# Twelve matmuls of ones at the head of TensorE's program, and the gate's load moved to another queue

**Trace summary.** How to read it: one execution, slowest core, us unless ns; L and a number is a source line. 1 busy time by engine, 2 the same in 40 slices (tenths; PEclk the granted TensorE clock), 3 DMA queues, 4 the chain that set the end, 5 groups by cost and what they waited for, 6 DMA issues and landing times.

```text
span 1373.6 us, 21128 instructions
## 1 busy us (share of the span) xinstructions
PE 1356.6 (99%) x7222; PEld 1225.5 (89%) x7222; DVE 869.5 (63%) x1635; ACT 498.7 (36%) x1019; POOL 399.6 (29%) x291
## 2 busy tenths in 40 slices
PE   7999999999999999999999999999999999999999
PEld 6887999999999999999999999999999998888888
DVE  6876776556565555556566555556566578666666
ACT  6773324333333222233333222233333245343332
POOL 4232332222223332222223333222223210233320
PEclk9999999999999999999999999999999999999999
DMA  6501010000000110000000111000000110001102
GB/s 246 207 9 63 18 45 31 32 31 32 31 31 31 46 45 32 31 31 31 31 31 31 46 37 39 31 31 31 31 31 31 40 53 1 31 32 39 39 15 92
DMA packets 19089, 60.72 MB, mean 44 GB/s; under 512 B 2624, under 2 KB 3648, under 8 KB 18496
## 3 DMA queue, kind: packets, MB, share of 16 engines
q1 hardware_dynamic: 18480, 59.78, 12.6%
q10 hardware_dynamic: 528, 0.02, 0.0%
HBM read 56.64 MB, written 3.15 MB: 44 GB/s over the span
## 4 chain that ended last, share of the span: by engine, by line
PE 96%; DVE 2%; ACT 1%; issue 1%; DMA 0%; POOL 0%; ACTq 0%; DVEq 0%; POOLq 0%
PE bank L1312 15%; PE bank L1313 15%; PE bank L1314 15%; PE bank L1253 14%; PE bank L1256 14%; PE bank L1255 14%; PE bank L1384 3%; PE bank L1369 1%; PE bank L1347 1%; PE bank L1350 0%; PE bank L1204 0%; PE bank L1484 0%; PE bank L1216 0%; DVE bank L957 0%; DVE hid_lo L962 0%
## 5 line engine op out<-in xcount | busy, mean ns | idle before, releaser
L1312 PE MATMUL bank<-w_hi,hid_hi 128*128 128x512 f32 x960 | 374.4, 390 | 1.3 <-DVE hid_lo L962 1.3
L1314 PE MATMUL bank<-w_hi,hid_lo 128*128 128x512 f32 x960 | 373.8, 389 | 0.0
L1313 PE MATMUL bank<-w_lo,hid_hi 128*128 128x512 f32 x960 | 373.7, 389 | 0.0
L1040 DVE SCALAR_TENSOR_TENSOR acc<-bank,prob,acc 128x512 f32<-128x512 f32 x336 | 252.1, 750 | 177.9 <-PE bank L1314 176.2
L375 POOL TENSOR_TENSOR w_lo<-raw_up,w_hi 128x1024 fp32r<-128x1024 f32 x40 | 97.5, 2437 | 800.4 <-ACT w_hi L406 800.4
L1253 PE MATMUL bank<-xT_hi,w_hi 128*128 128x384 f32 x704 | 237.3, 337 | 3.0 <-ACT acc L577 1.2
L1255 PE MATMUL bank<-xT_lo,w_hi 128*128 128x384 f32 x704 | 236.2, 336 | 0.7 <-issue 0.7
L1256 PE MATMUL bank<-xT_hi,w_lo 128*128 128x384 f32 x704 | 236.7, 336 | 0.0
L495 ACT COPY spare<-bank 128x384 f32<-128x384 f32 x72 | 34.5, 479 | 526.9 <-PE bank L1256 526.9
L1314 PEld LDWEIGHTS bank<-w_hi,hid_lo 128*128 128x128 f32 x960 | 180.2, 188 | 37.6
L1312 PEld LDWEIGHTS bank<-w_hi,hid_hi 128*128 128x128 f32 x960 | 180.2, 188 | 37.5 <-issue 1.7
(11 more groups left out here) (128 smaller groups left out, 1585.9 us busy)
## 6 DMA issues: line engine op xcount, KB each, us to landing
raw_up<-w_up SPq DMA_DIRECT2D x40, 512.0 KB, 3.3
raw_dn<-w_down SPq DMA_DIRECT2D x40, 512.0 KB, 3.2
k_sb<-k_band SPq DMA_DIRECT2D x6, 512.0 KB, 6.9
v_sb<-v_band SPq DMA_DIRECT2D x6, 512.0 KB, 7.7
y<-acc SPq DMA_DIRECT2D x12, 256.0 KB, 2.1
q_sb<-qT SPq DMA_DIRECT2D x8, 256.0 KB, 5.0
k_sb<-k_band SPq DMA_DIRECT2D x2, 1024.0 KB, 10.7
v_sb<-v_band SPq DMA_DIRECT2D x2, 1024.0 KB, 12.7
```

The source lines that it names most:

```text
L1040: last = nc.vector.scalar_tensor_tensor(out=acc[:, i, :], in0=y, scalar=share, in1=acc[:, i, :], op0=ALU.mult, op1=ALU.add)
L1312: pe.matmul(dst, hi, w2_hi[:, j % 2, f, :], start=(f == 0), stop=False)
L1313: pe.matmul(dst, hi, w2_lo[:, j % 2, f, :], start=False, stop=False)
L1314: last = pe.matmul(dst, lo, w2_hi[:, j % 2, f, :], start=False, stop=(f == 1))
```

**Old kernel.**

| | before |
|---|---|
| time, median of 3 runs | 1375.55 us (1374.52 to 1378.08) |
| profiled execution, time | 1375.61 us |
| profiled execution, span | 1373.6 us |
| PE busy | 1356.6 us (99%) |
| DVE busy | 869.5 us (63%) |
| ACT busy | 498.7 us (36%) |
| POOL busy | 399.6 us (29%) |
| chain that ended last | PE 96%, DVE 2%, ACT 1%, issue 1% |
| first matmul of the program | 7.58 us from the span's start |

**Computes.**

```python
# q, k, v: (2, 8, 768, 64)
scores = scale * np.matmul(q, k.transpose(0, 1, 3, 2))
is_global = pos[None, :] < int(n_global)              # 8
is_local = (rel >= 0) & (rel < int(n_local))          # 96
dist = np.where(is_global & ~is_local, float(n_local), np.abs(rel).astype(np.float32))
scores = scores - slopes[:, None, None] * dist[None, :, :]
scores = np.where(is_global | is_local, scores, -1e9)
a = softmax(scores)
x = heads_to_rows(np.matmul(a, v))                    # (1536, 512)

logits = x @ w_gate                                   # w_gate (512, 8)
P = np.exp(logits - logits.max())
for _ in range(8):
    P /= P.sum(1, keepdims=True) + 1e-09
    P /= P.sum(0, keepdims=True) + 1e-09
    P *= N / E
out = sum(P[:, e:e + 1] * (np.maximum(x @ w1[e], 0) @ w2[e]) for e in range(8))   # F = 1024

h = out @ w_in                                        # (1536, 2048)
y = (h * (1 / (1 + np.exp(-1.702 * h)))) @ w_out
```

**Patch.** Two things. TensorE's program waits for `ones` and then issues twelve 128x128 float32 matmuls of `ones` by `ones` into bank 7, whose result nobody reads, before it waits for the flag. The gate's load goes from ScalarE's queue to SyncE's, behind the q, k and v of tile 0 and ahead of those of tile 1; ScalarE waits for it at the same place as before.

```diff
+        WARM = 12
...
             for part in range(len(LOADS)):
                 load(0, part)
+                if part == 0:
+                    sp.dma_start(gate_raw[:, :, :], w_gate.rearrange("(k p) e -> p k e", p=P)).then_inc(s_graw, 16)
             sp.dma_start(raw_up[:, :, :].rearrange("p k n -> p (k n)"), w_up[0, 0]).then_inc(s_rup, 16)
...
         @block.scalar
         def _(act):
-            act.dma_start(gate_raw[:, :, :], w_gate.rearrange("(k p) e -> p k e", p=P)).then_inc(s_graw, 16)
             act.wait_ge(s_graw, 16)
             nc.scalar.copy(gates[:, :, 0:E], gate_raw[:, :, :]).then_inc(s_gate, 1)
...
+            pe.wait_ge(s_ones, 1)
+            for n in range(WARM):
+                pe.matmul(bank[7][:, 0:P], ones[:, :], ones[:, :], start=True, stop=True)
             banded_pe = path(pe)
```

**Outcome.** The edit hardly moved the run time (-0.16%).

The changed kernel takes 1373.52 us (median of 15 runs, 1373.13 to 1376.58), the kernel before 1375.89 us in the same series (15 runs, 1373.97 to 1381.68). The ratio is 0.9984, 95% interval 0.9976 to 0.9992: a gain of about 2.2 us (1.1 to 3.3), clear of noise and within 0.3%.

What follows compares the result with a forecast made beforehand. TensorE was taken to bound the kernel almost everywhere, but the flag, tables and slow TensorE its first 20 us. Two score groups at 0.9 us each plus about 0.5 us gave 2 to 2.3 us, so 1373.5 us, range 1371.8 to 1375.7.

Steps and rivals of the forecast that it cites:

- The ones fit the empty stretch: TensorE's start: twelve matmuls from about 2 us, 0.25 to 0.43 us each, end by about 7 us and cost nothing.
- The slow rate costs two groups of eight scores 0.9 us each and 0.5 us between them: TensorE's first scores: fast rate saves 0.9 us per group, about 0.5 us on transposes and products; sum 2 to 2.3 us.
- what lies ahead of 12.5 us: Before 12.49 us: gain not all to be had, since VectorE waits for GpSimd's bias tables, which nothing speeds up.
- ScalarE's late gate would eat the early gain, but not the later one: ScalarE's start: gate arrives at about 7 us instead of 4.22, bias tables nearly 1 us later, eating only early gain.
- The gain lasts to the end, since TensorE is saturated: Rest of the kernel: the 2 to 2.3 us should last to the end because TensorE is saturated behind it.
- The strongest way to the other side: Late gate delays ScalarE's first tables and exponentials about 1 us, ones bring no fast rate: 1376.5 us; no chance of its own.

**Why the prediction was right.**

The forecast was 1373.5 us with a gain of 2 to 2.3 us, and 1373.52 us was measured. The main cause is the one it named: work ahead of the flag has TensorE at its fast clock when the first scores come. With the twelve matmuls of ones alone the kernel took 1372.70 us, 3.4 us under before; with the same twelve instructions moving 2 columns each it took 1376.05 us, as before within the interval; with the gate's load moved alone 1375.48 us, also as before within it. That the sum came out to 0.02 us is partly luck, for the single terms were less good.

- **The ones fit the empty stretch: right.** At an estimated 0.25 to 0.43 us each they were to be through by about 7 us. They run from 1.96 to 7.45 us, at about 0.43 us each (twenty-four records, mostly 0.21 us from the start of one to the next), the slow end of the estimate. They hold the first scores up a little: these start 1.60 us behind the writing of the flag, and 1.31 us with the gate's load moved and no ones.
- **The slow rate costs two groups of eight scores 0.9 us each and 0.5 us between them: the right size, but not the whole.** In the traced execution of the ones alone, in which the clock held, the two groups take 1.13 and 1.14 us in place of 2.08 and 2.04. From tile 1's scores to tile 2's TensorE works 5.99 us in place of 8.48, so 1.85 us come from the groups and 0.64 from the rest. Two things were left out. TensorE can't use all of it: 0.51 us of it are idle time, since the chain to tile 2 then runs through the load of tile 2's k and ScalarE's work behind it. And there is a gain ahead of tile 1's scores, which start at 10.87 us in place of 11.57, because the first scores and transposes are faster. The prediction thought little of what lies ahead of 12.5 us, since VectorE waits there for GpSimd's last bias table. VectorE's wait does stay (to 12.51 against 12.49 us with the ones alone), but TensorE doesn't wait with it. The sum is 2.49 less 0.51 plus 0.70, which is the 2.7 us by which tile 2 starts sooner.
- **The clock holds once it is fast: silently assumed, and untrue in 8 executions of 27.** In those the mean granted clock is 0.998 or less, and the time is 1374.68 us or more in place of about 1373.3. In the first traced execution of the changed kernel the clock is at half (1.2 GHz) from 10.8 to 17.6 us. Ahead of the fall TensorE stood idle from 8.53 to 9.79 us and for another 0.33 us before 10.55. Eight matmuls of ones in the first of these waits left one fall in 12 executions; with the ones alone, where that wait is 0.97 us in the trace, it was 2 in 12. That the idle stretch is what makes the clock fall is likely and not shown, and one fall is left with the first wait filled.
- **ScalarE's late gate would eat the early gain, but not the later one: half right.** The gate was expected at about 7 us and is copied at 6.92. ScalarE's first table then starts at 7.78 us, 0.26 us later than before and not 1 us, because only 0.64 us lie between the end of the copy and the table. That is enough to eat part of the early gain: with the gate's load moved alone the flag is written 0.54 us sooner and tile 1's scores start 0.22 us sooner. The later gain suffers too, which the prediction ruled out. Behind the gate in SyncE's queue stand tiles 1 and 2, and at the fast clock tile 2's k sets the pace: it lands at 12.53 us with both changes (in the execution with the first wait filled, the one of both changes traced at the fast clock) and at 12.04 with the ones alone, and tile 2 starts at 17.86 and 17.37 us. Of the executions in which the clock held, the median is 1373.29 us with both changes and 1372.65 with the ones alone on the same chip. So the gate's move shows no gain at the slow clock and costs 0.6 us at the fast one.
- **The gain lasts to the end, since TensorE is saturated: nearly, and a term was missing.** Of the 2.7 us with the ones alone 2.4 are left at 101 us (the second load of the up weights is issued at 101.26 us in place of 103.63). Then the added instructions bring 0.5 us more. In the two traces without them TensorE has two waits near 120 us, 1.8 and 2.0 us together, in which it waits for nothing that the profile shows; in the five with them, the one with two columns included, it has one of 1.0 to 1.4 us. The spans of before and of the ones alone differ by 2.8 us. What these waits are stays open. In the kernel before a transfer of the instruction queue is recorded in each of the two windows with a wait (116 to 118.6 and 118.6 to 122 us). In the changed kernel none is recorded from 116 to 118.6 us, where its one wait lies, but one from 112 to 116 and one from 118.6 to 122 us, and the kernel before has such a transfer from 122 to 126 us too, where TensorE doesn't wait. Waits for code are a possible reading that no run tests.

So the errors cancel. Between the medians, with the clock held, the ones alone bring 3.5 us, of which the shifted program is 0.5 and the clock, by difference, about 3 (the traces show 2.4 to 2.7), against 2 to 2.3 forecast. The gate's move takes 0.6 us back, and the executions with a fall raise the median a little.

The Trainium skill, page "TensorE: Matmul & The Clock Gate", Part 1, says that TensorE's default state is the throttled one, which activity releases, and that the same kernel shows different numbers of slow matmuls in different runs. The traces agree: the same early scores take 2.08 us without work ahead of them and 1.16 us with it, and the ones took 5.49 and 4.46 us in two executions of one kernel.

The strongest way to the other side, that the ones would not bring the fast clock and the late gate would cost 1 us (1376.5 us), didn't come. All five traces with ones bear on it: in the four with 128 columns each the first sixteen scores take 1.16 to 1.31 us, and only behind the ones with 2 columns do they take 2.08.

**What to carry to other kernels.**

If an engine that starts slow has empty time ahead of its first use, work put there can bring the fast clock for nothing. Judge it by the durations of the first real matmuls: the ones with 128 columns made them fast here, the ones with 2 columns didn't. Look also at the first idle stretch behind them, since here the clock fell again in 8 executions of 27. And where an engine gets faster, look for what sets the pace next. Here it was the load of tile 2's k and ScalarE's work behind it, so part of TensorE's gain went into idle time, and a small load put ahead of that k, which showed no cost while TensorE was slow, cost 0.6 us once it was fast.

**What the runs showed of the hardware.**

- Twelve float32 matmuls of 128 x 128 by 2 columns at the start of the program gave a row of 5.28 us, as long as twelve by 128 columns (5.28 and 5.49 us). So their time was not set by the columns; the weight loads have a median of 0.33 us in both, which makes them the likely limit, not a shown one. TensorE reads as busy throughout that row, but the scores behind it take 2.08 us, where behind the row with 128 columns they take 1.16. Being busy in the profile didn't by itself bring the fast clock.
- The column of the granted clock reads 1.00 from the start of the traces, also where the matmuls run at half rate (eight scores in 2.04 us in place of 1.14), and agrees with their durations from the first recorded fall on. A mean clock of 1.000 over the kernel before says nothing of its first 18 us.
- When the fast clock comes differs between executions of one kernel: the ones took 5.49 us in one and 4.46 us in another. The three kernels whose first scores were slow scatter widely (before 1373.20 to 1381.01 us, gate's load alone 1373.83 to 1377.16, two columns 1373.72 to 1377.32), while ten of twelve executions with the ones alone lie within 0.63 us. That the time at which the fast clock comes makes the scatter is likely; two traces, one with it at 18.2 us and one at about 20, differ by 1.1 us in span.
- Moving a load of 16 KB from ScalarE's queue to the fifth place of SyncE's brought the counts, a load of 2 KB issued at 0.74 us in both, 0.5 us sooner (2.7 to 2.8 us to landing in the four traces with the move, 3.3 in the three without), and cost 0.2 MB or more of throughput in the first 13 us (3.46 to 3.50 MB against 3.69 to 3.72).
- Twelve added matmuls (24 records) at the head of TensorE's program changed waits near 118 and 122 us, more than a hundred microseconds behind them: from the third load of the up weights to the fourth it is 55.23 to 55.28 us in the five traces with them and 55.71 and 55.81 in the two without.
